# All chunks of the first FFN ahead of the second's, with the second batch's transform between chunks 2 and 3

## The edit

Before the first FFN chunk only batch 0 is folded and transformed. Then come phase 1 of chunks 0 to 2, the transform of batch 1, phase 1 of chunks 3 to 5, and phase 2 of chunks 0 to 5, all unrolled. The fold of batch 1 is cut into steps that VectorE (`eo_b`), GpSimd (`fold_b`) and ScalarE (`turn_b`) do between the tiles of chunks 0 and 1 and the first two of chunk 2 (`chore`). U and V stay on the chip; only part of the mid row of V goes through memory, to be spread over the partitions. The mid row of U (`mid_row`) is now computed per batch, broadcast to 128 partitions. x3 of each chunk is stored to memory and loaded again (`store_y`, `load_x3`). GpSimd takes the low parts of G for all but the first piece. All four trig tables of a block come in one load. Buffers have fixed addresses and share space in a new way. Only added and kept lines are shown; the removed ones are in the kernel above.

```diff
+        def bank(kind, c, f):
+            return 4 + 2 * ((f + (kind == 2 or c >= CH)) % 2)
+
+        def y_count(kind, c):
+            return c if kind == 1 else NC + c
+
+
+        def before(kind, c):
+            if kind == 2:
+                return (2, c - 1) if c else (1, NC - 1)
+            return (1, c - 1) if c else None
+
+        def slot_before(kind, c, f):
+            if f >= LAG:
+                return kind, c, f - LAG
+            prev = before(kind, c)
...
+        def piece_at(c, f):
+            if c == 0 and f % 2 == 1 and f < 2 * N_WO1 - 1:
+                return (f + 1) // 2
+            if c in (CH, CH + 1) and f % 2 == 1:
+                return N_WO1 + (c - CH) * (FT // 2) + f // 2
+            return None
 
...
+            def spread_mid(b):
+                sp.wait_ge(odd_out[1], b + 1)
+                sp.dma_start(mid_dram[b:b + 1, :], uv[0:1, 1, NB:NK]).then_inc(mid_stored, 16)
+                sp.wait_ge(mid_stored, 16 * (b + 1))
+                if b:
+                    sp.wait_ge(a_copied, CH * FT)
+                sp.dma_start(mid[:, NB:NK], mid_dram[b:b + 1, :].broadcast_to([P, NK - NB])).then_inc(mid_in, 16)
+
+            def store_y(kind, c):
+                for s in range(2):
+                    sp.wait_ge(y_act, 2 * y_count(kind, c) + (s + 1))
+                    sp.wait_ge(y_dve, 2 * y_count(kind, c) + (s + 1))
+                    if kind == 1:
+                        sp.dma_start(x3_dram[c, :, s], y[:, s]).then_inc(y_stored[s], 16)
+                    else:
+                        sp.dma_start(out[c, s].rearrange("(t p) n -> p t n", p=P), y[:, s]).then_inc(y_stored[s], 16)
+
+            def load_x3(c):
+                if c == 0:
+                    sp.wait_ge(ab_done, halves(NC - 2, FT - 1, 1))
+                else:
+                    sp.wait_ge(x3_lo_done, 4 * c)
+                for s in range(2):
+                    sp.wait_ge(y_stored[s], 16 * (c + 1))
+                sp.dma_start(x3_in[:, :, :, :], x3_dram[c]).then_inc(x3_in_done, 16)
...
+            load_x(1)
             load_w(2)
             load_w(3)
             load_trig(0)
             load_x(2)
             load_trig(1)
             load_trig(2)
             sp.dma_start(al[:, :], alpha).then_inc(al_in, 16)
...
+            for n in range(F // PIECE):
+                sp.wait_ge(G_row_done, n + 1)
+                for t in range(n * PIECE // P, (n + 1) * PIECE // P):
+                    sp.dma_start(g_mid[:, t:t + 1], G_row[0:1, t * P:(t + 1) * P].rearrange("o (p n) -> o p n", n=1),
+                                 allow_slow_non_contiguous=True).then_inc(g_mid_in[n], 16)
             for n in range(4):
                 load_piece(n)
+            load_x(3)
+            load_x(4)
+            spread_mid(0)
             for n in range(4, N_WO1):
                 load_piece(n)
+            load_x(5)
+            store_y(1, 0)
+            store_y(1, 1)
+            spread_mid(1)
+            store_y(1, 2)
+            for n in range(N_WO1, N_WO1 + 12):
                 load_piece(n)
+            store_y(1, 3)
+            for n in range(N_WO1 + 12, N_WO1 + N_W2):
+                load_piece(n)
+            load_x3(0)
+            store_y(1, 4)
+            load_x3(1)
+            store_y(1, 5)
+            for c in range(NC):
+                if c + 2 < NC:
+                    load_x3(c + 2)
+                store_y(2, c)
             for s in range(2):
+                sp.wait_ge(y_stored[s], 16 * 2 * NC)
...
+            def transform(b, j, q, parts, base, done):
+                k = rows(j)
+                wait_folded(b, j, q)
+                for n, what in enumerate(parts):
+                    matrix = {(0, EVEN_0): COS_4N, (0, EVEN_2): COS_2, (0, ROT_C): COS_4N, (0, ROT_S): SIN_4N,
+                              (1, EVEN_0): SIN_4N, (1, EVEN_2): SIN_2, (1, ROT_C): COS_4N, (1, ROT_S): SIN_4N}[q, what]
+                    last = nc.tensor.matmul(PS[:, base + n, 0:W], folded[0:k, j, q, what, 0:P], trig_sb[0:k, j, matrix, :],
+                                            start=(j == 0), stop=(j == ST - 1))
                 if j == ST - 1:
+                    last.then_inc(done[q], 1)
+
+
+            def mid_row(b, j, base):
+                k = rows(j)
+                wait_folded(b, j, 0)
+                for n, (what, matrix) in enumerate(((EVEN_0, COS_4N), (EVEN_2, COS_2))):
+                    data = folded[0:k, j, 0, what, DE - 1:DE].broadcast_to([k, P])
+                    last = nc.tensor.matmul(PS[:, base + n, 0:W], data, trig_sb[0:k, j, matrix, :],
+                                            start=(j == 0), stop=(j == ST - 1))
+                if j == ST - 1:
+                    last.then_inc(mid_done, 1)
 
...
+            def first_product(kind, c, f):
+                set_ = bank(kind, c, f)
+                was = slot_before(kind, c, f)
+                if kind == 1 and c in (0, CH) and f == 0:
+
+                    if c == 0:
+                        pe.wait_ge(even_out[1], 1)
+                    else:
+                        pe.wait_ge(odd_out[1], 2)
+                elif kind == 1 and c in (0, CH) and f == 1:
+                    pe.wait_ge(mid_out, 1 if c == 0 else 2)
+                else:
...
                 if kind == 1:
...
+            def second_product(kind, c, f):
                 i = f % 2
+                if kind == 1 and c == 0 and f == 0:
+
+                    pe.wait_ge(even_out[0], 1)
+                    pe.wait_ge(odd_out[1], 1)
+                if kind == 1 and c == 0 and f % 2 == 0:
+                    pe.wait_ge(piece_lo, f // 2 + 1)
                 for s in range(2):
...
+            def phase(kind, c, start=0):
                 for f in range(start, FT):
+                    first_product(kind, c, f)
+                    was = slot_before(kind, c, f)
+                    if was:
+                        second_product(*was)
 
             G_products()
+            pe.wait_ge(G_raw_done, 2 * 2)
+            pe.wait_ge(G_row_done, 2)
+            for j in range(ST):
+                transform(0, j, 0, EVEN, 0, even_done)
+                if j == 0:
+                    pe.wait_ge(G_raw_done, 2 * 4)
+                    pe.wait_ge(G_row_done, 4)
+                transform(0, j, 0, ODD, 2, odd_done)
+                transform(0, j, 1, EVEN, 4, even_done)
+                mid_row(0, j, 6)
+            pe.wait_ge(odd_out[0], 1)
+            transform(0, 0, 1, ODD, 2, odd_done)
+            first_product(1, 0, 0)
+            transform(0, 1, 1, ODD, 2, odd_done)
+            first_product(1, 0, 1)
+            transform(0, 2, 1, ODD, 2, odd_done)
+            phase(1, 0, LAG)
+            phase(1, 1)
+            phase(1, 2)
+
+
+            pe.wait_ge(g_done, halves(CH - 1, FT - 2, 1))
+            for j in range(ST):
+                transform(1, j, 0, EVEN, 4, even_done)
+            pe.wait_ge(g_done, halves(CH - 1, FT - 1, 1))
+            for j in range(ST):
+                transform(1, j, 1, EVEN, 6, even_done)
+            pe.wait_ge(even_out[0], 2)
+            for j in range(ST):
+                transform(1, j, 0, ODD, 4, odd_done)
+            pe.wait_ge(even_out[1], 2)
+            for j in range(ST):
+                transform(1, j, 1, ODD, 6, odd_done)
+            pe.wait_ge(odd_out[0], 2)
+            for j in range(ST):
+                mid_row(1, j, 4)
+
+            for c in range(CH, NC):
+                phase(1, c)
+            pe.wait_ge(piece_lo, N_WO1 + N_W2)
+            for c in range(NC):
+                phase(2, c)
             for f in range(FT - LAG, FT):
...
+            def G_evacuate(n):
+                act.wait_ge(G_done, 2 * n + 2)
+                nc.scalar.activation(w_raw[:, n, 0, :], PS[:, 4 + n, :], ACT.Copy).then_inc(G_raw_done, 1)
+                nc.scalar.activation(w_raw[:, n, 1, :], PS[:, n, :], ACT.Copy, scale=not_mid[:, 0:1]).then_inc(G_raw_done, 1)
+                nc.scalar.activation(G_row[0:1, n * PIECE:(n + 1) * PIECE], PS[0:1, n, :], ACT.Copy).then_inc(G_row_done, 1)
+
...
+            def turn_b(j, q):
+                k = rows(j)
+                act.wait_ge(ab_b_v_done if q else ab_b_u_done, j + 1)
+                if j:
+                    act.wait_ge(fold_b_done if q else rot_b_u_done, j)
+                else:
+                    act.wait_ge(fold_v_done, ST)
+                    act.wait_ge(rot_u_done, ST)
+                for u in range(2):
+                    last = nc.scalar.activation(turned[0:k, q, u], ab[0:k, q], ACT.Copy, scale=turn_sb[0:k, u, j:j + 1])
+                last.then_inc(turned_b_v if q else turned_b_u, 1)
+
+            def even_copy(b, q):
+                act.wait_ge(even_done[q], b + 1)
+                if b:
+                    act.wait_ge(uv_lo_done, 2 * CH)
+                base = 4 * q if b == 0 else 4 + 2 * q
+                nc.scalar.activation(uv[:, q, AT_0:AT_0 + W], PS[:, base, 0:W], ACT.Copy)
```

(285 more changed lines are left out.)

725 lines of the change are left out of this document (229 added, 496 removed).

## The program it belongs to

```python
x                      # (2, 3008, 256) f32
X = fft(fft(x, axis=1), axis=2).real.reshape(6016, 256)
h = X @ w_in1          # (256, 2048)
g = maximum(h, 0) + alpha * minimum(h, 0)
Y = g @ w_out1         # (2048, 256)
h = Y @ w_in2
g = h * (1 / (1 + exp(-h)))
return g @ w_out2      # (6016, 256)
```

## Where the time went without the edit

| | |
|---|---|
| time, median of 3 runs | 992.77 us |
| profiled execution: time, span | 990.42 us, 988.6 us |
| TensorE (PE) busy | 970.8 us, 98% |
| VectorE (DVE) busy | 592.0 us, 60% |
| ScalarE (ACT) busy | 428.6 us, 43% |
| GpSimd (POOL) busy | 333.1 us, 34% |
| chain that ended last | PE 92% |

### One profiled run, no edit

The page is one execution under the profiler, slowest core; times in us unless marked ns, Lnnn a source line. Parts: engine busy times, 40 slices in busy tenths (PEclk is TensorE's granted clock), DMA queues, the critical chain, the costliest instruction groups (busy, mean ns, idle before and its releaser), DMA issues.

```text
span 988.6 us, 12128 instructions
## 1 busy us (share of the span) xinstructions
PE 970.8 (98%) x4172; PEld 784.6 (79%) x4172; DVE 592.0 (60%) x957; ACT 428.6 (43%) x713; POOL 333.1 (34%) x300
## 2 busy tenths in 40 slices
PE   7799999999999999999999999999999999999998
PEld 3458888888888888888888888888888888888886
DVE  5889988644468844458844358854348854444343
ACT  3458777622246632237642227642217642222221
POOL 4759898700027710017720006730006740000000
PEclk9999999999999999999999999999999999999999
DMA  9663220000010000010000001000001000001001
GB/s 283 180 200 103 64 79 1 11 0 1 1 63 2 10 1 0 0 40 23 0 10 0 0 0 62 0 10 0 0 0 42 0 0 1 1 1 43 1 1 42
DMA packets 17847, 31.46 MB, mean 32 GB/s; under 512 B 3760, under 2 KB 13865, under 8 KB 17062
## 3 DMA queue, kind: packets, MB, share of 16 engines
q1 hardware_dynamic: 17816, 31.07, 10.1%
HBM read 21.79 MB, written 9.26 MB: 31 GB/s over the span
## 4 chain that ended last, share of the span: by engine, by line
PE 92%; DVE 0%; issue 0%
PE PS L415 31%; PE PS L414 31%; PE PS L416 31%; DVE stage L765 0%; DVE a_sb L779 0%
## 5 line engine op out<-in xcount | busy, mean ns | idle before, releaser
L871 POOL TENSOR_TENSOR g_lo<-h,g_hi 128x502 fp32r<-128x502 f32 x192 | 241.0, 1277 | 447.1 <-ACT g_hi L610 447.1
L415 PE MATMUL PS<-g_hi,wo_lo 128*128 128x502 f32 x768 | 299.6, 390 | 0.0
L414 PE MATMUL PS<-g_lo,wo_hi 128*128 128x502 f32 x768 | 298.9, 389 | 0.5 <-ACT uv_out L543 0.5
L416 PE MATMUL PS<-g_hi,wo_hi 128*128 128x502 f32 x768 | 298.9, 389 | 0.0
L617 ACT ACTIVATE h<-PS 128x502 f32<-128x502 f32 x192 | 113.0, 591 | 365.3 <-PE PS L416 365.2
L803 DVE CAST g_hi<-h 128x502 fp32r<-128x502 f32 x192 | 80.4, 419 | 294.1 <-PE PS L416 294.1
L414 PEld LDWEIGHTS PS<-g_lo,wo_hi 128*128 128x128 f32 x768 | 144.2, 188 | 31.4 <-ACT uv_out L543 0.9
L415 PEld LDWEIGHTS PS<-g_hi,wo_lo 128*128 128x128 f32 x768 | 144.6, 188 | 30.4
L416 PEld LDWEIGHTS PS<-g_hi,wo_hi 128*128 128x128 f32 x768 | 144.4, 188 | 29.7
L605 ACT ACTIVATE PS<-h,slope 128x502 f32<-128x502 f32 x192 | 123.5, 675 | 86.3 <-DVE h L787 86.2
L795 DVE SCALAR_TENSOR_TENSOR h<-PS,sign,h 128x502 f32<-128x502 f32 x192 | 133.2, 736 | 23.9 <-ACT PS L605 23.9
(11 more groups left out here) (84 smaller groups left out, 729.2 us busy)
## 6 DMA issues: line engine op xcount, KB each, us to landing
out_dram<-stage SPq DMA_DIRECT2D x12, 502.0 KB, 3.3
xin<-xfold_dram SPq DMA_DIRECT2D x4, 1032.0 KB, 13.3
stage<-w_out_dram SPq DMA_DIRECT2D x16, 256.0 KB, 3.3
uv_scratch<-uv_out SPq DMA_DIRECT2D x4, 753.0 KB, 6.1
uv<-uv_scratch SPq DMA_DIRECT2D x6, 502.0 KB, 4.0
w_raw<-w_in_dram SPq DMA_DIRECT2D x8, 256.0 KB, 6.9
stage<-w_in_dram SPq DMA_DIRECT2D x8, 256.0 KB, 2.9
xin<-xfold_dram SPq DMA_DIRECT2D x2, 975.6 KB
```

The costliest lines, as they stand in the source:

```text
L414: nc.tensor.matmul(dst, a_hi, b_lo, start=first, stop=False)
L415: nc.tensor.matmul(dst, a_lo, b_hi, start=False, stop=False)
L416: last = nc.tensor.matmul(dst, a_hi, b_hi, start=False, stop=final)
L871: nc.gpsimd.tensor_tensor(g_lo[:, i, s, :], h[:, i, s, :], g_hi[:, i, s, :].bitcast(F32), ALU.subtract).then_inc(lo1_done, 1)
```

## Timing with the edit

The edit cost 0.63% of the run time.

The changed kernel takes 998.63 us (median of 5 runs, 997.61 to 999.09) against 992.48 us for the kernel before in the same measurement: a ratio of 1.0063, 95% interval 1.0048 to 1.0078, so 6.2 us slower. Measured again later it took 996.41 against 991.93 us, 1.0043 (1.0030 to 1.0057), 4.5 us slower; why the two ratios differ by 0.002 is not known. The profiled execution of after has a span of 995.8 us, 7.2 more than before's.

What follows compares the result with a forecast made beforehand. The prediction took TensorE to bound the kernel, so only its idle time and added matmuls could move. It summed 992.8 - 0.8 + 1.5 + 2.5 = 996 us, range 990 to 1001.

Steps and rivals of the forecast that it cites:

- The trade of idle time for matmuls: TensorE around the FFN's start: start at 42.6 us plus 20.1 us of later transform matmuls, 62.7 against 63.5; 0.8 us less.
- the waits for the last fold: TensorE before the FFN: waits for batch 0's last fold, about 6.6 us per fold on VectorE, within the 42.6 us start.
- The six new matmuls of the mid row: Transform on TensorE: six of all its matmuls are new, as the mid row is computed for each batch; 4.0 us.
- 1.5 us for VectorE's odd copy between the first tiles: Between the first two FFN tiles: VectorE's odd copy stands there and costs about 1.5 us.
- 2.5 us for GpSimd's backlog in chunk 1: Chunk 1: GpSimd needs 4.2 us per tile against TensorE's 4.1, and twice waits for ScalarE's late turn; 2.5 us.
- The chunks cost the same in any order: FFN chunks: TensorE is busy in all of every window, so reordering the chunks costs nothing.
- The way to the other side: Two tiles' slack hides GpSimd's backlog, folds end 2 us sooner, only saved idle time counts: 989.5 us; chance of faster 0.18.
- the forecast's two costs: VectorE's odd copy between the first two FFN tiles, 1.5 us, and GpSimd's backlog in chunk 1, 2.5 us.

## Afterwards

### Why the change made the kernel slower

The kernel became slower, by 6.2 us when first measured and by 4.5 us when measured again, because TensorE waits three times in chunk 0 for the low parts of G that GpSimd now makes between FFN tiles. With four of the six parts made ahead of chunk 0, in 5.4 us of otherwise idle GpSimd time, and nothing else touched, the kernel took 990.82 us against 996.41 us for the changed kernel beside it and 991.93 us for the kernel before. These 5.6 us are more than the whole loss of 4.5 us in that measurement. Without the waits the rest of the change is a gain of 1.1 us (ratio 0.9987, 0.9978 to 0.9996).

GpSimd's timeline in the changed kernel shows the mechanism:

```profile
34.88 0.19 POOL L921 COPY folded<-folded 121x2 f32<-121x2 f32 x1
41.40 1.29 POOL L977 TENSOR_TENSOR wo_lo<-stage,wo_hi 128x512 fp32r<-128x512 f32 x1 [6.33 <-ACT wo_hi L599]
45.67 2.51 POOL L1012 TENSOR_TENSOR g_lo<-h,g_hi 128x502 fp32r<-128x502 f32 x2 [2.99 <-ACT g_hi L655]
48.13 1.31 POOL L983 TENSOR_TENSOR G_lo<-w_raw,G_hi 128x512 fp32r<-128x512 f32 x1
51.67 2.55 POOL L1012 TENSOR_TENSOR g_lo<-h,g_hi 128x502 fp32r<-128x502 f32 x2 [2.23 <-ACT g_hi L655]
54.16 1.30 POOL L977 TENSOR_TENSOR wo_lo<-stage,wo_hi 128x512 fp32r<-128x512 f32 x1
55.40 2.52 POOL L1012 TENSOR_TENSOR g_lo<-h,g_hi 128x502 fp32r<-128x502 f32 x2
57.84 1.31 POOL L983 TENSOR_TENSOR G_lo<-w_raw,G_hi 128x512 fp32r<-128x512 f32 x1
```

Tile 4 needs the first two parts of G_lo (L983). GpSimd stands idle from 35 to 41 us, but takes up the first part at 48.13, behind the splits of tile 0, and the second at 57.84, behind those of tile 2. TensorE's order is first product of tile 4, then second product of tile 2: it asks for the second part of G_lo before it asks for the split of g of tile 2, behind which GpSimd has put it. So it waits from 56.0 to 59.3 us, although GpSimd had stood idle for 2.23 us just before it took up the split of tile 2 (it waited for the high part from ScalarE) and could have made the part then. Tiles 8 and 12 wait 0.74 and 0.78 us for the same reason; there GpSimd has gaps of only 0.2 to 1.0 us ahead of the late part. After the first wait TensorE's granted clock is at half of 2.4 GHz for 3.4 us (matmuls 0.42 us apart instead of 0.23), 1.5 us more; in the run without the waits the FFN has no such stretch. The Trainium skill, "TensorE: Matmul & The Clock Gate", Part 1, has 1.2 GHz as the clock of an idle or cold TensorE; the trace agrees on the level, a granted clock of 0.5 behind a wait of 3.30 us.

The prediction's steps:

- **The trade of idle time for matmuls.** The forecast put the FFN's start at 42.6 us instead of 63.5, with 20.1 us of transform matmuls behind it, so a net gain of 0.8 us. The start came at 40.58 us, and the 34 transform matmuls behind it took 20.70 us, 18.46 more than the 4 that stood there before the change. The net gain is 4.4 us; the forecast was too small by 3.6. The FFN started 2.0 us sooner than it was put (of the waits for the last fold, which the forecast had in its 42.6 us without a sum, none came), and the 30 matmuls cost 18.5 us and not 20.1: 0.62 us each from start to start, not 0.67.
- **The six new matmuls of the mid row, put at 4.0 us.** Right in kind. With four of them left out the transform part took 1.6 us less of their 2.4 us; the other 0.8 us came back, 0.5 of it as a wait of chunk 3 for VectorE's copy of V.
- **1.5 us for VectorE's odd copy between the first tiles.** Wrong: in the first tiles TensorE waits 0.4 and 0.6 us, as much as before.
- **2.5 us for GpSimd's backlog in chunk 1.** This is the main step that failed: the wait was put into the wrong place and on the wrong ground. From 110 to 140 us TensorE is busy 30.00 of 30.00 us with GpSimd at 26.03, and no wait of TensorE in the whole run is for the fold steps or the late turns. The loss on GpSimd's account is in chunk 0 and twice as large: 5.3 us from one matmul to the next. By the timeline its largest part, the wait of 3.30 us, comes from the order of GpSimd's work and not from its amount. No run tests the order alone, since both edits that removed the waits also took parts of G out of chunk 0. The diff pointed to it: a part made behind the split of tile f is wanted by the first product of tile f+2, which stands ahead of the second product of tile f, the one that needs the split.
- **The chunks cost the same in any order.** Wrong by 3.1 us. TensorE is 100% busy in both, but FFN matmuls are 228.02 instead of 227.25 ns apart; in phase 2, which has 2.6 of the 3.1 us, 228.27 instead of 227.12. Unrolling is not the cause: the kernel before with its loop written out kept 226.96 ns in phase 2. Moving one buffer of the changed kernel, the low part of x3 of the odd chunks, brought their phase 2 from 228.39 to 227.62 ns and left the even ones alone. So the place of a buffer is shown as the cause for 0.9 us; for the other 2.2 us it is argued from that.
- **The way to the other side.** It was named rightly: if GpSimd's work is hidden only the saved idle time counts, 989.5 us (its own terms, 992.8 less 0.8 and less 2, give 990.0). With the G_lo waits away the kernel took 990.82, but this is no proof of it: the gain of 4.4 us and the 3.1 us of wider spacing stand in that time too.

So +3.2 us was forecast against the 992.8 us then known, and +6.2 measured. That the direction and the range held is in good part luck: none of the forecast's two costs came, and the costs that did come were not in it. Against the 7.56 us by which the last matmul starts later in the profiled pair: 3.2 forecast, less 3.6 of gain that was not seen and 4.0 of costs that did not come, plus costs that were not seen: 5.3 us of waits for G_lo, 1.5 at half clock, 3.1 of wider spacing and 2.1 of all the rest.

About 1 us of these last 2.1 us is a wait in chunk 3. VectorE had to wait for ScalarE, which waited 3.01 us for a piece of the second FFN's weights, as ScalarE's timeline of the changed kernel shows:

```profile
276.92 0.63 ACT L599 ACTIVATE wi_hi<-stage 128x512 fp32r<-128x512 f32 x1 [3.01 <-DMA stage<-w_in_dram]
```

The load stands in the queue behind the store of chunk 2's x3, which can only go once chunk 3 has started. No run took this wait away, so its price of about 1 us is read from the trace alone.

### What to carry to other kernels

When work is dealt out between the tiles of a pipelined loop, check each consumer's position in the in-order program against what stands ahead of the producer's chore: a chore behind the split of tile f can be late for what TensorE does before it needs that split, even where the producer stood idle shortly before (3.30 us of wait here, 2.23 us of idle time ahead of it). Put such work into the idle time ahead of the loop first. And when buffers are laid out anew under a TensorE that is always busy, compare the spacing of its matmuls, not only its busy share.

### What the hardware showed that was not expected

- **The place of a buffer changes the spacing of matmuls, repeatably.** Undisturbed matmuls of 128x502 are 220 to 239 ns apart from start to start. Each position in the loop of the kernel before has its own value, the same within 2 ns in all four passes, and in phase 2 of the changed kernel two runs agree within 1 ns at every position. Means of phase 2: 226.96 and 227.91 ns for two placements of x3 in the kernel before, 228.39 and 227.62 for two in the kernel after. What about the addresses does it was not found.
- **A VectorE instruction with two inputs in SBUF can be held up over several GpSimd instructions.** It took 5.24 us instead of 0.67 while GpSimd ran four in a row. It ended 0.5 us after GpSimd had stopped. In the kernel before the split of U and V for chunk 1 takes 3.33 us and ends 1.1 us after GpSimd has stopped; the others like it take 1.20. The Trainium skill, "SBUF — State Buffer", section "SBUF: two separate sides", says that VectorE instructions with two SBUF inputs and GpSimd's share a port pair, that whichever starts first has it for its whole instruction and the other is blocked. The trace agrees on the blocking; here it lasted over several GpSimd instructions. A shift of the order by some us makes or removes it: with four parts ahead the same split took 0.67 us.
- **A wait of TensorE of 2 us or more was often followed by a stretch at half clock, but not always.** The changed kernel has such a stretch of 3.4 us after the wait of 3.30 us, the run with two parts ahead one of 3.4 us after the wait of 2.17 us, and the kernel before one of 3.4 us after its wait of 2.83 us for the first trig tables. But the kernel before also waits 3.60 us, from 43.4 to 47.0 us, and its granted clock stays at 1.00, as its window from 40 to 60 us shows (PE busy 15.91 us, clock 1.00). The same wait of 3.3 us in chunk 0 was followed by 3.4 us at half clock in one run and went with 6.8 us of it in another. After the waits of 0.8 us and less in the FFN there was none. What decides it these runs do not show.
